# Turning r and k by blocks of 32 on VectorE instead of on TensorE

## What was changed

From tile 8 on (TURN = 8) TensorE no longer turns r or k. SyncE loads each of them a second time, in 32 transfers a tile, so that 32 time steps lie on the 32 partitions of a strip of a head (dimensions 0 to 31, or 32 to 47), with the four groups of 32 steps side by side. VectorE transposes each 32x32 block and multiplies the powers of w in behind. There is one buffer for the blocks of r and one for those of k; GpSimd clears them once. The old loads of r and k stay, since the diagonal, the update and the scaled k still need them; scaled r is no longer made from tile 8 on. To find room, `above` has one buffer where it had two, so ScalarE waits for the sum one step closer. The waits that kept TensorE's turns and the router's logits apart in one bank go.

```diff
@@ -34,6 +34,8 @@
 HT = P // 2
+QT = P // HALF
+TURN = 2 * B
 
@@ -133,6 +135,7 @@
     r_v, k_v, v_v = (a.rearrange("b h (n p) d -> b n p h d", p=P) for a in (r, k, v))
+    r_b, k_b = (a.rearrange("b (q two) (n a t) d -> b n two t q a d", two=2, a=QT, t=HALF) for a in (r, k))
     NQ = 4
@@ -184,7 +187,8 @@
     mid = here("mid", [P, NM, CT])
-    above = here("above", [P, 2, CT])
+    above = here("above", [P, CT])
+    xbuf_at = used[0]
     xbuf = here("xbuf", [P, KD, CT])
@@ -194,7 +198,9 @@
     attn_at = used[0]
-    tab_r, tab_k = here("tab_r", [P, H, D]), here("tab_k", [P, H, D])
+    tab_r, tab_k = again("tab_r", [P, H, D], FP32, xbuf_at + CT * 4), here("tab_k", [P, H, D])
+    powers = here("powers", [P, NPAIR, P])
+    k_blk = here("k_blk", [P, NPAIR, QT, HALF])
     u_rep = here("u_rep", [P, H, D])
@@ -225,6 +231,7 @@
     sc_at = used[0] - H * P * 4
+    r_blk = again("r_blk", [P, NPAIR, QT, HALF], FP32, sc_at - 4 * H * DP * 4)
     sc_half = again("sc_half", [P, H, HT], FP32, sc_at)
@@ -243,7 +250,6 @@
     e_sb, e_sq = xsq[0:E, 1, 0:HD], xsq[0:E, 2, 0:HD]
-    powers = xbuf[:, 0, :].rearrange("p (q t) -> p q t", q=NPAIR)
     flip = xsq[:, 0, 0:P]
@@ -260,11 +266,13 @@
     v_loaded = [sem(f"v_loaded{i}") for i in range(B)]
+    blk_loaded = [sem("r_blk_loaded"), sem("k_blk_loaded")]
+    blanked = sem("blk_blanked")
     xT_stored = sem("xT_stored")
...
     S = {n: sem(n) for n in ("scaled", "ru_done", "ruk_done", "q_ready", "vz_done", "diag_done", "rt_done", "kt_done", "rt_sb", "kt_sb",
-                             "k_scaled", "r_scaled", "sc_done", "masked", "diag_act", "u_done", "y_done", "halved", "summed", "stated", "x_hi", "x_lo", "h_done",
+                             "k_scaled", "r_scaled", "r_turned", "k_turned", "sc_done", "masked", "diag_act", "u_done", "y_done", "halved", "summed", "stated", "x_hi", "x_lo", "h_done",
                              "clamped", "over", "squared", "g_sum", "g_hi", "g_lo", "g_used", "x_ready", "x_out",
@@ -317,10 +325,6 @@
         return a_ps[half][:, 0:KD * HT].rearrange("p (k t) -> p k t", k=KD)
-
-    def logits_through(eng, it, slot):
-
-        wait(eng, "l_out", it // B - (2 if it % B >= slot else 3))
 
@@ -379,7 +383,7 @@
             if n > 1:
-                wait(sp, "r_scaled", it - 2 * B)
+                wait(sp, "r_scaled", min(it - B, TURN - 1) - B)
                 wait(sp, "scaled", it - 2 * B)
@@ -391,6 +395,19 @@
             sp.dma_start(rkv[:, b, 2], v_v[b, n]).then_inc(v_loaded[b], 16)
+
+        def load_blocks(it):
+            n, b = it // B, it % B
+            for j, (dst, src) in enumerate(((r_blk, r_b), (k_blk, k_b))):
+                if it == TURN:
+                    sp.wait_ge(blanked, 2)
+                else:
+                    wait(sp, ("r_turned", "k_turned")[j], it - 1 - TURN)
+                for s in range(4):
+                    low, high = ((0, HALF), (HALF, D))[s % 2]
+                    for pr in range(NPAIR):
+                        sp.dma_start(dst[s * HALF:(s + 1) * HALF, pr, :, 0:high - low],
+                                     src[b, n, s // 2][:, pr, :, low:high]).then_inc(blk_loaded[j], 16)
 
@@ -430,6 +447,10 @@
             load_v(it)
+            if it - 2 >= TURN:
+                load_blocks(it - 2)
+        load_blocks(NTILE - 2)
+        load_blocks(NTILE - 1)
 
@@ -492,6 +513,11 @@
 
+        def blank_blocks():
+            pool.memset(k_blk[:, :, :, :], 0.0).then_inc(blanked, 1)
+            wait(pool, "rt_done", TURN - 1)
+            pool.memset(r_blk[:, :, :, :], 0.0).then_inc(blanked, 1)
+
         pool.wait_ge(u_loaded, 16)
@@ -510,6 +536,8 @@
                 clear_halves()
+            if it == TURN:
+                blank_blocks()
             rest_of_v(it, vz[:, it % 2])
@@ -626,11 +654,11 @@
                 at = c * NF1 + f
-                if attn and f % 4 == 2 and it + 1 < NTILE:
+                if attn and f % 4 == 2 and it + 1 < TURN:
                     turned_k(it + 1)
                 wait(act, "clamped", c, f + 1)
-                wait(act, "g_sum", c, f - 1)
-                raises(act.activation(above[:, f % 2], h_ps[f % 2][:, :], ACT.Relu, bias=minus_one[:, :]), "over")
+                wait(act, "g_sum", c, f)
+                raises(act.activation(above[:, :], h_ps[f % 2][:, :], ACT.Relu, bias=minus_one[:, :]), "over")
                 raises(act.activation(mid[:, at % NM], mid[:, at % NM], ACT.Square, bias=half_col[:, :], scale=0.5), "squared")
@@ -640,7 +668,7 @@
                     rows_y(it)
-                    if it + 1 < NTILE:
+                    if it + 1 < TURN:
                         turned_r(it + 1)
@@ -717,8 +745,27 @@
             wait(dve, "u_done", 1 if it == B else it - 1)
-            wait(dve, "kt_done", 1 if it == B else it - 1)
+            wait(dve, "kt_done", 1 if it == B else min(it, TURN) - 1)
             raises(dve.tensor_tensor(a.ks[:, :, 0:D], rkv[:, it % B, 1], tab_k[:, :, :], ALU.mult), "scaled")
+
+        def over_pairs(t):
+            return t[:, :].rearrange("p (q t) -> p q t", q=NPAIR)
+
+        def turn_k(it):
+
+            dve.wait_ge(blk_loaded[1], (it - TURN + 1) * 256)
+            wait(dve, "sc_done", it - 1)
+            raises(dve.transpose(set_a.kT[:, :], k_blk[:, :, :, :].rearrange("p q a t -> p (q a t)")), "k_turned")
+            wait(dve, "k_turned", it - TURN)
+            raises(dve.tensor_tensor(over_pairs(set_a.kT), over_pairs(set_a.kT), powers[:, :, ::-1], ALU.mult), "kt_sb")
+
+        def turn_r(it):
+
+            dve.wait_ge(blk_loaded[0], (it - TURN + 1) * 256)
+            wait(dve, "y_done", it - 1)
+            raises(dve.transpose(set_a.rT[:, :], r_blk[:, :, :, :].rearrange("p q a t -> p (q a t)")), "r_turned")
+            wait(dve, "r_turned", it - TURN)
+            raises(dve.tensor_tensor(over_pairs(set_a.rT), over_pairs(set_a.rT), powers[:, :, :], ALU.mult), "rt_sb")
 
@@ -898,6 +945,8 @@
                     next_state(3)
+                if attn and f % 4 == 0 and it >= TURN:
+                    turn_r(it)
                 if attn and f % 4 == 1:
@@ -906,12 +955,14 @@
                 wait(dve, "squared", c, f + 1)
-                raises(dve.tensor_tensor(mid[:, at % NM], mid[:, at % NM], above[:, f % 2], ALU.add), "g_sum")
+                raises(dve.tensor_tensor(mid[:, at % NM], mid[:, at % NM], above[:, :], ALU.add), "g_sum")
                 if attn and f % 4 == 1:
...
                         add_update(it, 1)
-                    if it + 1 < NTILE:
+                    if it + 1 < TURN:
                         scale_r(it + 1)
+                if attn and f % 4 == 2 and TURN <= it + 1 < NTILE:
+                    turn_k(it + 1)
                 if attn and f % 4 == 3 and it + 1 < NTILE:
@@ -963,9 +1014,6 @@
             wait(pe, "kt_sb", it - 1)
-            logits_through(pe, it, 3)
-            if it == 2 * B + 1:
-                pe.wait_ge(e_step, 2 + NORM_STEPS + 6)
             turn_to(it, 1)
@@ -1102,8 +1150,8 @@
             wait(pe, "l_out", c - 1)
-            if c < NC - 2:
-                wait(pe, "rt_sb", (c + 2) * B + 2)
+            if c == 0:
+                pe.wait_ge(e_step, 2 + NORM_STEPS + 6)
             for kk in range(KD):
@@ -1155,7 +1203,7 @@
             pe.wait_ge(e_step, 2 + NORM_STEPS + 4)
-            wait(pe, "rt_sb", 2 * B)
+            wait(pe, "rt_sb", TURN - 1)
             for kk in range(KD):
```

More of the change, by code:

```diff
@@ L1278, in stage_general @@
     y_seg, own_y = sb("y_seg", [P, SEG, DQ]), sb("own_y_seg", [P, SEG, DQ])
-    sb = region(a.mid_at, (5 + KD) * CT * 4)
+    sb = region(a.mid_at, (4 + KD) * CT * 4)
     st, kv, weighed = sb("state_q", [P, DQ, D]), sb("kv", [P, DQ, D]), sb("weighed", [P, DQ, D])
@@ L1559, in sb @@
         at[0] += (n + 31) // 32 * 32
-        assert at[0] <= a.mid_at + 5 * CT * 4
+        assert at[0] <= a.mid_at + 4 * CT * 4
         return t
```

## The program it belongs to

```python
def _attn_ref(r, k, v, w, u):            # r, k, v: (4, 8, 768, 48)
    B, H, S, D = r.shape
    state = np.zeros((B, H, D, D), dtype=np.float32)
    y = np.zeros_like(r)
    for t in range(S):
        kt, vt, rt = (k[:, :, t], v[:, :, t], r[:, :, t])
        cur = np.einsum('bhd,bhe->bhde', u[None] * kt, vt)
        y[:, :, t] = np.einsum('bhd,bhde->bhe', rt, state + cur)
        state = w[None, :, :, None] * state + np.einsum('bhd,bhe->bhde', kt, vt)
    return y

def _moe_ref(x, w_in, w_out):            # x: (3072, 384), w_in: (384, 2048)
    h = x @ w_in
    g = np.where(h >= 1, h, np.where(h <= -1, 0.0, (h + 1) ** 2 / 4))
    return g @ w_out
# then _moe2_ref: the same rows through the expert of the largest logit (8 experts, 384 x 1024 x 384)
```

## The kernel as it stood

| what | before |
|---|---|
| median of three runs | 725.86 us |
| profiled execution, own time | 725.35 us |
| its span | 723.6 us |
| PE busy (TensorE's matmuls) | 704.8 us, 97% |
| DVE busy (VectorE) | 415.4 us, 57% |
| ACT busy (ScalarE) | 309.8 us, 43% |
| stretch 203 to 251 us: PE, DVE, ACT busy | 48.00, 32.36, 23.83 us |
| DMA share in that stretch | 0.19 |
| packets in all | 88338 |
| chain that ended last: PE, DVE, SP's queue | 85%, 5%, 3% |
| L890 clamp, L909 sum, L877 low half (VectorE), mean | 691, 748, 760 ns |
| granted clock of TensorE | 0.999 |

### Profiler output for the unedited kernel

One profiled execution on the slowest core, in us unless ns is written; L12 is line 12 of the kernel. 1 busy time (PEld: TensorE's weight loads), 2 busy tenths in 40 slices (PEclk: granted clock), 3 DMA queues, 4 the chain that ended last, 5 costly groups with the idle time before them and its releaser, 6 DMA issues.

```text
span 723.6 us, 16588 instructions
## 1 busy us (share of the span) xinstructions
PE 704.8 (97%) x6835; PEld 592.8 (82%) x6836; DVE 415.4 (57%) x776; ACT 309.8 (43%) x560; POOL 104.5 (14%) x153
## 2 busy tenths in 40 slices
PE   5999999999999999999999999999999999999997
PEld 5778778888888888888888888888789899898986
DVE  6979887756667676656666654566363232323222
ACT  4567664544454444544454445556522111112120
POOL 7410022222111222221112200000330000000000
PEclk9999999999999999999999999999999999999999
DMA  9885121111121101211010000321302020202111
GB/s 159 198 214 122 34 56 42 38 35 34 34 78 34 25 11 34 78 35 34 12 46 2 3 1 1 132 88 45 135 1 88 1 87 1 88 0 87 38 48 47
DMA packets 88338, 40.67 MB, mean 56 GB/s; under 512 B 77112, under 2 KB 84928, under 8 KB 88256
## 3 DMA queue, kind: packets, MB, share of 16 engines
q1 hardware_dynamic: 86400, 34.61, 19.7%
q10 hardware_dynamic: 1856, 4.93, 1.9%
HBM read 30.10 MB, written 9.44 MB: 55 GB/s over the span
## 4 chain that ended last, share of the span: by engine, by line
PE 85%; DVE 5%; SPq 3%; ACT 2%; issue 2%; DMA 1%; ACTq 0%; DVEq 0%
PE x_ps L1175 25%; PE h_ps L1193 23%; PE a_ps L1871 14%; PE h_ps L1885 7%; PE x_ps L1885 7%; PE l_ps L948 2%; PE a_ps L1051 1%; PE a_ps L1011 1%; DVE mid L909 1%; PE a_ps L1025 1%; PE a_ps L1069 1%; DMA wout_raw<-in_moe_w_out 1%; PE a_ps L1062 1%; SPq L399 1%; ACT mid L634 1%
## 5 line engine op out<-in xcount | busy, mean ns | idle before, releaser
L1175 PE MATMUL x_ps<-g_p,wout_hi 128*128 128x512 f32 x576 | 182.8, 398 | 0.7 <-issue 0.7
L1193 PE MATMUL h_ps<-x0T,win_hi 128*128 128x512 f32 x576 | 178.3, 391 | 0.7 <-DVE x0T L788 0.7
L1193 PEld LDWEIGHTS h_ps<-x0T,win_hi 128*128 128x128 f32 x576 | 107.5, 188 | 23.5 <-DVE x0T L788 0.9
L1175 PEld LDWEIGHTS x_ps<-g_p,wout_hi 128*128 128x128 f32 x576 | 104.6, 188 | 22.5 <-issue 1.4
L633 ACT ACTIVATE above<-h_ps,minus_one 128x512 f32<-128x512 f32 x96 | 66.0, 687 | 113.7 <-DVE mid L890 112.5
L1175 PE MATMUL x_ps<-g_p,wout_lo 128*128 128x512 f32 x288 | 112.6, 391 | 0.0
L1193 PE MATMUL h_ps<-x0T,win_lo 128*128 128x512 f32 x288 | 112.2, 390 | 0.0
L890 DVE TENSOR_SCALAR mid<-h_ps 128x512 f32<-128x512 f32 x96 | 66.3, 691 | 78.4 <-PE h_ps L1193 78.1
L1871 PE MATMUL a_ps<-x0T,w_p 128*128 128x512 f32 x432 | 107.6, 395 | 0.9 <-issue 0.9
L2014 DVE SCALAR_TENSOR_TENSOR g_p<-a_ps,g_p 128x512 fp32r<-128x512 f32 x48 | 33.2, 692 | 130.0 <-ACT g_p L1798 126.7
L909 DVE TENSOR_TENSOR mid<-mid,above 128x512 f32<-128x512 f32 x96 | 71.8, 748 | 59.6 <-ACT mid L634 59.4
(11 more groups left out here) (254 smaller groups left out, 688.1 us busy)
## 6 DMA issues: line engine op xcount, KB each, us to landing
xr<-xT_scratch SPq DMA_DIRECT2D x8, 768.0 KB, 5.0
rkv<-in_v SPq DMA_DIRECT2D x24, 192.0 KB, 3.7
xT_scratch<-xbuf ACTq DMA_DIRECT2D x6, 768.0 KB, 4.6
out<-acc SPq DMA_DIRECT2D x12, 384.0 KB, 2.7
rkv<-in_r SPq DMA_DIRECT2D x20, 192.0 KB, 3.8
rkv<-in_k SPq DMA_DIRECT2D x20, 192.0 KB, 4.1
win_raw<-in_moe_w_in SPq DMA_DIRECT2D x48, 64.0 KB, 3.1
wout_raw<-in_moe_w_out SPq DMA_DIRECT2D x4, 768.0 KB, 6.7
```

Of the source, the lines that this page charges most:

```text
L1175: last = pe.matmul(x_ps[kk][:, :], (wout_hi, wout_lo)[a][:, f, cols], g_p[:, at % NG, b], start=(f == 0 and n == 0), stop=(f == NF1 - 1 an ...
L1193: last = pe.matmul(h_ps[f % 2][:, :], (win_hi, win_lo)[a][:, f // QF, kk, cols], x0T[:, c % 2, b, kk], start=(kk == 0 and n == 0), stop=(k ...
```

## Measured

Slower: a run takes 14.3% more time than it did.

The changed kernel took 829.09 us (median of four runs, 827.44 to 831.25) against 725.63 us for the kernel before: a ratio of 1.1427, 95% interval 1.1399 to 1.1455. It is slower by about 103 us. The forecast of 760 us had the direction and the mechanism, but only a third of the loss (34 us of 103), and its range ended at 815.

A forecast was written before the change was run, and what follows sets the result against it. TensorE was taken as the limit before; a ring of 23.5 us against 19.1 to 19.5 adds 60 us over 15 tiles, less 5 of slack, less 20 saved: 35 us more, so 760 us, range 726 to 815.

The forecast's parts named there:

- What TensorE saves: On TensorE, eight turns fewer in each of 16 tiles, 0.157 us each: 1.25 us a tile and 20 us in all.
- the ring: SyncE's loads of k behind r's, landing, then VectorE's work to r's next turn: 23.5 us against TensorE's 19.1 to 19.5.
- VectorE's and ScalarE's part: VectorE's added work, about 2 us a tile, would alone hide; the two ScalarE copies that go had cost nothing.
- The length of the ring: Per tile, 13 us of issues, 2.5 us of landing and 8 us of VectorE's work: 23.5 us.
- the 32 issues: SyncE's small loads of a tile, about 0.42 us each with its gap, 13 us in all.
- the landing: Time for the small loads to arrive after their issue: some 2.5 us more (1.9 to 4.9).
- VectorE's leg: From k's turn to r's, ten VectorE operations and two of ScalarE, 0.55 to 0.72 us each: about 8 us.
- The ends of the ring: Only the start had a term: 5 us of slack, taken off the 60 us that 15 tiles add.
- The other side: Small loads issue at 0.28 us or less, the ring fits inside TensorE's tile: 708 us; chance of faster 0.13.

## Review

### Why the direction was right and the size wrong

**What TensorE saves: mis-sized.** The forecast took 20 us, by the busy time of TensorE's transposes (3.76 us for 24, so 1.25 us a tile). That busy time overlaps that of the matmuls on either side. The starts of the neighbours tell it better. TensorE's timeline of the kernel before around one tile's turns (start us, duration us; line 948 turns k, then r):

```profile
205.43 0.39 PE L1193 MATMUL h_ps<-x0T,win_lo 128*128 128x512 f32 x1
205.66 0.60 PE L948 MATMUL l_ps<-ident,ks 128*128 128x128 f32 x4
206.19 0.43 PE L1051 MATMUL a_ps<-rT,state 128*32 128x64 f32 x16
...
207.26 0.59 PE L1069 MATMUL a_ps<-sc_half,vz 64*32 64x64 f32 x32
207.78 0.66 PE L948 MATMUL l_ps<-ident,rs 128*128 128x128 f32 x4
208.19 0.70 PE L1175 MATMUL x_ps<-g_p,wout_hi 128*128 128x512 f32 x2
```

And the same places in the kernel with the loads of k issued ahead of those of r, where TensorE turns nothing:

```profile
184.21 0.39 PE L1241 MATMUL h_ps<-x0T,win_lo 128*128 128x512 f32 x1
184.53 0.43 PE L1099 MATMUL a_ps<-rT,state 128*32 128x64 f32 x16
...
185.60 0.59 PE L1117 MATMUL a_ps<-sc_half,vz 64*32 64x64 f32 x32
186.12 0.73 PE L1223 MATMUL x_ps<-g_p,wout_hi 128*128 128x512 f32 x2
```

From the last h matmul to the first y matmul it was 0.76 us and is 0.32; from the last y group to the next matmul it was 0.93 us and is 0.52. So the transposes are worth 0.44 + 0.41 = 0.85 us in this tile, by estimate 13.6 us for 16 tiles. Over 15 tiles the mean says the same: 20.70 us from one turned k to the next before, 19.87 us with k's loads issued first. The kernel with k's loads first took 714.23 us against 726.54, which is 12.3 us less. The missed size of this term is not what made the forecast too low: while the ring is longer than TensorE's tile, the ring sets the time, and what TensorE saves there only makes its holes wider. The saving stands in the forecast's sum twice with opposite signs, in the tile of at most 19.5 us that it took from the ring's length and in the 20 us taken off behind, and over 15 tiles the two nearly cancel.

**VectorE's and ScalarE's part: right.** The forecast said that VectorE's added work, some 2 us a tile, would by itself hide and that ScalarE's copies had cost nothing. With the blocks loaded for one tile alone (later tiles turn these again) and every turn kept on VectorE, the kernel took 721.72 us, faster than before in spite of one late start of 6.8 us. With all of the loads and those of k first, VectorE's busy time was 28.3 us more than before, 1.8 us a tile; in the stretch from 200 to 250 us it was busy for 39.05 us and TensorE for all 50.

**The ring: the right mechanism, and the main cause.** The forecast said that SyncE's loads of k stand behind those of r, which wait until VectorE has turned the r of the tile before, so that issues, landing and VectorE's work form a ring longer than TensorE's tile. This was shown: when only the order of the two groups of loads was turned round, the time fell from 829.09 to 714.23 us, with every load, byte and VectorE operation kept; VectorE's waits for the blocks of k fell from 126.5 to 2.6 us. With a quarter of each transfer and all 32 transfers it stayed at 826.2 us; with half of the transfers it fell to 719.08 us. The cause is the time of 32 issues in one queue between the turn of r and the next turn of k, and neither the packets nor the bandwidth.

**The length of the ring: the step that failed.** The forecast was 13 us for the 32 issues, 2.5 us to the landing and 8 us to the next turn of r, 23.5 us in all. In the means of the 15 rings the trace after has 17.07 us, 1.30 us and 8.73 us, 27.1 us in all (115.30 to 521.83 us from the first turn of k to the last). So the issues took 4.1 us more than forecast, VectorE's leg 0.7 us more and the landing 1.2 us less. 0.42 us was taken for one issue with its gap; the queue has 0.43 us plus 0.04 to 0.05 us of gap, which makes 15 us of 32, and the issues of 1.0 to 2.2 us bring the other 2 us. The kernel before already said so. Its loads of w_in, the weights of the first feed-forward layer, went out 12 in a row in 6.49 to 7.15 us, 0.54 to 0.60 us each:

```profile
23.14 6.99 SPq L399 DMA_DIRECT2D win_raw<-in_moe_w_in  x12
...
33.22 6.49 SPq L399 DMA_DIRECT2D win_raw<-in_moe_w_in  x12
...
42.74 7.15 SPq L399 DMA_DIRECT2D win_raw<-in_moe_w_in  x12
```

The forecast used the median of single durations instead, for a queue that nothing crowded. 3.6 us a tile over 15 tiles are 54 us of the 67 that it lacked (102 us between the two profiled spans, where 35 were forecast). For the landing it took 2.5 us where the median of the same loads of w_in was 3.3, without giving a reason.

VectorE's leg, from the start of k's turn to the start of r's, was 6.7 to 7.2 us in most tiles and 9.8 to 10.0 us in the four in which the router's logits of the chunk before also come in. There the chain runs through TensorE (start us, duration us):

```profile
171.50 0.65 PE l_ps L1162 x8
172.16 3.59 PE x_ps L1223 x9
175.74 2.06 PE h_ps L1241 x9
```

Nine matmuls right behind the hole took 3.59 us and the next nine 2.06. In the four tiles the first nine took 3.56 to 3.91 us, so TensorE's lower clock behind its holes lengthened the rings by some 6.7 us in all, by estimate. In two further tiles the chain has nine matmuls of h that took 4.22 us, and the leg was 8.1 and 8.4 us, at most 2.2 us more in all. The forecast had no such term.

**The ends of the ring.** The forecast gave 5 us of slack at its start. There was a loss instead: the first block load left at 97.29 us, right behind GpSimd's clearing of the buffers (the second began at 96.73 us and took 0.54), and with r's loads ahead, so the first turn of k came at 115.30 us, where ScalarE's copy of the turned k stood at 103.05 us before. With k's loads first it came at 108.21 us. From the last turn to the end it was 303.9 us, against 310.1 before; what gave these 6 us back stays open. So the 102.1 us by which the profiled spans differ (825.7 against 723.6) divide into 12.2 at the start, 15 x (27.1 - 20.7) = 96 in the rings, and -6.2 at the end. The two ends make +6 us where the forecast had -5.

**The other side.** The forecast named issues of 0.28 us or less as what would make the kernel faster. The kernel gets faster without that: with the loads of k ahead of those of r it took 714.23 us, and its 32 issues were no shorter.

### What to carry to other kernels

In this kernel's queue, which sent off its transfers in program order, one wait held up everything behind it, and k's turn with it for 126.5 us. So a transfer that is needed first must not stand behind one that waits for a later event. Where many small transfers pass between a wait and their use, the number of issues times their distance in a whole train (not the median of single issues) goes into the ring. Before an operation is moved off a full engine, write down the ring that its new inputs close, "buffer free, issue, land, use, buffer free", and hold its length against the time of one tile. What removed matmuls are worth is read from the distance between the starts of their neighbours, and not from their busy time: here 0.85 us a tile and not 1.25.

### What the runs showed of the hardware

One transfer issued by SyncE cost 0.43 us and a gap of 0.04 us whether it moved 128 pieces or 32 (median 432 and 421 ns), and an issue of a load of v before, 192 KB, took 0.37 us where the queue had stood free. In the trains of 16 about one issue in sixteen took 1.0 to 2.2 us; what those wait for stays open, since they are there with a quarter of the packets too (up to 1.97 us).

A VectorE transpose of 128x512 fp32 values took 711 ns, as long as other operations of that size (687 ns for the clamp). The kernel is laid out for an operation that turns blocks of 32 by 32, and that is why the loads had to bring the blocks into place. The Trainium skill, page "VectorE: DVE Perf Modes", section "The three transpose paths", says that VectorE's transpose works on 32x32 blocks only; no run here tries another shape.

TensorE's granted clock fell with its holes. In the changed kernel it was 0.86 to 0.93 in stretches of 50 us between 150 and 500 us, and 1.00 from 550 us on; its 6707 matmuls were busy for 724.8 us, where the same number took 692.1 us with k's loads first and a clock of 1.00. In the kernel whose blocks were loaded for one tile alone, the hole of 6.8 us was followed by matmuls that started 0.42 to 0.43 us apart from 118.34 to 122.34 us, the level of 1.2 GHz, and then 0.23 us apart, that of 2.4 GHz. In the changed kernel this is mostly a consequence and not a cause: TensorE stood in the ring in six tiles of the 16, where the lower clock cost some 7 to 9 us of the 103 by the estimate above.
